# The opening of a three-stage attention and mixture-of-experts kernel: loads on a second queue, first products by terms, weight splits rearranged

## The edit

The small constants, the modality table, its bias, the decay table, the coefficients and the gate weights are loaded from ScalarE's queue at the start; SyncE's queue keeps attention inputs and weights. The first two slices of `mm1` are interleaved term by term, with the low weights last. In the opening the output of chunk 0 comes before the scores of chunks 1 and 2, and `split_x1` on VectorE is done chunk by chunk. GpSimd subtracts four win pieces (0, 1, 4, 5) where it did two; VectorE keeps two (6, 7) inside group 0 where it had four, at other slices, as are the wout pieces. The bias is worked out in the opening, where it was in the last slices of group 0. The state's multiply becomes four `tensor_scalar` operations. Four matmuls whose result is not used run before the first scores.

```diff
         RAT_IN = 16 * 2
-        CONST_LATE_IN = 16 * 4
+        CONST_LATE_IN = 16 * 2
+        BIAS_IN = 16 * 2
...
+        POOL_WIN, VECTOR_WIN = (0, 1, 4, 5), (2, 3, 6, 7)
+        WIN_AT = {1: 6, 3: 7}
+        WOUT_AT = {2: 2, 4: 3, 6: 4, 8: 5, 10: 6, 12: 7}
...
-        def wout_piece_at(f):
-
-            return (f + 3) // 2 if f % 2 and (f + 3) // 2 < WCH else None
...
         @block.sync
...
-            load_first(0, QT, first_qk_in)
-            sp.dma_start(cst[:, soon], const[:, soon]).then_inc(const_in, 16)
-            load_first(0, K_, first_kv_in)
-            load_first(1, QT, first_qk_in)
-            load_first(1, K_, first_kv_in)
-            sp.dma_start(ydecay[:], const[:, CONST_COLS:CONST_COLS + YDECAY_COLS]).then_inc(ydecay_in, 16)
-            for c in range(2, GC):
+            for c in range(GC):
                 load_first(c, QT, first_qk_in)
                 load_first(c, K_, first_kv_in)
...
         @block.tensor
...
+            def mm1_term(f, n, wt, xt):
+                for kk in range(KT):
+                    t = nc.tensor.matmul(bank_h[f % 2][:], wt[:, kk, f * P:(f + 1) * P], xt[:, kk, :],
+                                         start=(n == 0 and kk == 0), stop=(n == 2 and kk == KT - 1))
+                return t
+
+            def mm1_first_two():
+
+                pe.wait_ge(x1_hi_ready, opened(GC))
+                pe.wait_ge(win_hi_done, WCH // 2)
+                for f in range(2):
+                    mm1_term(f, 0, win_hi, x1_hi)
+                pe.wait_ge(x1_lo_ready, opened(GC))
+                for f in range(2):
+                    mm1_term(f, 1, win_hi, x1_lo)
+                pe.wait_ge(win_lo_pool, 2)
+                pe.wait_ge(win_lo_dve, 2)
+                for f in range(2):
+                    mm1_term(f, 2, win_lo, x1_hi).then_inc(h_ready, 1)
...
+            def keep_clock(n):
+
+                pe.wait_ge(zeroed, 1)
+                still = state[:].rearrange("d p e -> d (p e)")
+                for _ in range(n):
+                    nc.tensor.matmul(banks_of(0, GC - 1)[0][:, 0:PAIRS * D], still[:, 0:P], still, start=True, stop=True)
+
+            keep_clock(4)
             pe.wait_ge(opened_all, 1)
-            for piece, c in ((scores, 0), (scores, 1), (output, 0), (scores, 2), (output, 1), (scores, 3), (output, 2),
-                             (output, 3)):
-                piece(0, c)
+            scores(0, 0)
+            output(0, 0)
+            scores(0, 1)
+            scores(0, 2)
+            output(0, 1)
+            scores(0, 3)
+            output(0, 2)
+            output(0, 3)
...
         @block.scalar
...
+            act.dma_start(cst[:, soon], const[:, soon]).then_inc(const_in, 16)
+            act.dma_start(modality_sb[:], modality.bitcast(I32).rearrange("p (t w) -> p t w", w=2)).then_inc(bias_in, 16)
+            act.dma_start(mod_bias_sb[:].rearrange("p m e -> p (m e)"),
+                          mod_bias.rearrange("(o m) e -> o (m e)", o=1).to_broadcast([P, NM * E])).then_inc(bias_in, 16)
+            act.dma_start(ydecay[:], const[:, CONST_COLS:CONST_COLS + YDECAY_COLS]).then_inc(ydecay_in, 16)
...
+            act.dma_start(cst[:, later], const[:, later]).then_inc(const_late_in, 16)
+            act.dma_start(wg[:].rearrange("p k e -> p (k e)"), w_gate).then_inc(const_late_in, 16)
+
+            split_x1(0, [0])
+            split_x1(0, [1])
             split_win(0)
-            split_x1(0, [0])
+            split_x1(0, [2])
             split_win(1)
-            split_x1(0, [1])
             split_win(2)
             split_win(3)
-            split_x1(0, [2])
             split_x1(0, [3])
...
             split_wout(0)
             split_wout(1)
+            split_win(4)
+            split_win(5)
...
         @block.gpsimd
...
-            for i in range(2):
+            for i in POOL_WIN:
                 split_win_low(pool, i, win_lo_pool)
...
         @block.vector
...
-                nc.vector.scalar_tensor_tensor(state[:], state[:], C("keepnext")[:, bass.ds(at(g, GC, c), 1)], decay,
-                                               ALU.mult, ALU.mult).then_inc(state_ready, 1)
+                for j in range(PAIRS):
+                    t = nc.vector.tensor_scalar(state[:, j], state[:, j], C("chunkdecay")[:, j:j + 1],
+                                                C("keepnext")[:, bass.ds(at(g, GC, c), 1)], ALU.mult, ALU.mult)
+                t.then_inc(state_ready, 1)
...
+            mask(0, 0)
+            bias_start()
+            for m in range(NM):
+                bias_of(m)
+            update_state(0, 0)
+            dve.wait_ge(ydecay_in, 16)
+            copy_x1(0, 0)
+            mask(0, 1)
+            mask(0, 2)
+            update_state(0, 1)
+            copy_x1(0, 1)
+            mask(0, 3)
+            split_x1(0, [0])
+            update_state(0, 2)
+            copy_x1(0, 2)
+            split_x1(0, [1])
+            update_state(0, 3)
+            copy_x1(0, 3)
+            split_x1(0, [2, 3])
+            split_win_low(dve, 2, win_lo_dve)
+            split_win_low(dve, 3, win_lo_dve)
+            split_wout_low(dve, 0)
+            split_wout_low(dve, 1)
...
-                    if first and f < WCH // 2:
-                        split_win_low(dve, WCH // 2 + f, win_lo_dve)
-                    if first and wout_piece_at(f) is not None:
-                        split_wout_low(dve, wout_piece_at(f))
-                    if first and f == FT - 6:
-                        bias_start()
-                    if first and f - (FT - 5) in range(NM):
-                        bias_of(f - (FT - 5))
+                    if first and f in WIN_AT:
+                        split_win_low(dve, WIN_AT[f], win_lo_dve)
+                    if first and f in WOUT_AT:
+                        split_wout_low(dve, WOUT_AT[f])
```

More of the change, by code:

```diff
@@ L188, in rational_moe_kernel @@
         const_late_in = sem("const_late_in")
+        bias_in = sem("bias_in")
         rat_in = sem("rat_in")
@@ L425, in load_wout @@
                 sp.dma_start(wout_pieces[i][1], wout_pieces[i][0]).then_inc(wout_in[i], 16)
-            soon = slice(0, CONST["ident"][0])
-            later = slice(CONST["ident"][0], CONST_COLS)
-            load_first(0, QT, first_qk_in)
-            sp.dma_start(cst[:, soon], const[:, soon]).then_inc(const_in, 16)
-            load_first(0, K_, first_kv_in)
-            load_first(1, QT, first_qk_in)
-            load_first(1, K_, first_kv_in)
-            sp.dma_start(ydecay[:], const[:, CONST_COLS:CONST_COLS + YDECAY_COLS]).then_inc(ydecay_in, 16)
-            for c in range(2, GC):
+            for c in range(GC):
                 load_first(c, QT, first_qk_in)
@@ L439, in _ @@
                 load_win(i)
-            sp.dma_start(rat[:, 0:4], rat_a.rearrange("(o n) -> o n", o=1).to_broadcast([P, 4])).then_inc(rat_in, 16)
-            sp.dma_start(rat[:, 4:6], rat_b.rearrange("(o n) -> o n", o=1).to_broadcast([P, 2])).then_inc(rat_in, 16)
             load_wout(0)
@@ L451, in _ @@
                 load_wout(2 * c + 1)
[L452 to L457, removed]
             def load_next(b, c):
@@ L536, in mm1 @@
                     pe.wait_ge(act_done, opened(at(g, FT, f - 1)))
-                if opening and f % (FT // 2) == 0:
-                    pe.wait_ge(win_hi_done, WCH // 2 if f == 0 else WCH)
-                fs = slice(f * P, (f + 1) * P)
+                if opening and f == FT // 2:
+                    pe.wait_ge(win_hi_done, WCH)
                 for n, (wt, xt) in enumerate(((win_hi, x1_hi), (win_lo, x1_hi), (win_hi, x1_lo))):
[L541 to L546, removed]
+                    if wt is win_lo and opening and f == FT // 2:
+                        pe.wait_ge(win_lo_pool, len(POOL_WIN))
+                        pe.wait_ge(win_lo_dve, len(VECTOR_WIN))
+                    if xt is x1_lo and f == 0:
                         pe.wait_ge(x1_lo_ready, opened(at(g, GC, GC)))
-                    for kk in range(KT):
-                        t = nc.tensor.matmul(bank_h[f % 2][:], wt[:, kk, fs], xt[:, kk, :],
-                                             start=(n == 0 and kk == 0), stop=(n == 2 and kk == KT - 1))
+                    t = mm1_term(f, n, wt, xt)
                 t.then_inc(h_ready, 1)
+            def mm1_term(f, n, wt, xt):
[15 more added lines that the diff above has]
+                    mm1_term(f, 2, win_lo, x1_hi).then_inc(h_ready, 1)
             def mm2(g, f):
@@ L590, in router_logits @@
                 t.then_inc(logit_ready, 1)
-            pe.wait_ge(opened_all, 1)
-            for piece, c in ((scores, 0), (scores, 1), (output, 0), (scores, 2), (output, 1), (scores, 3), (output, 2),
-                             (output, 3)):
-                piece(0, c)
+            def keep_clock(n):
[4 more added lines that the diff above has]
+            keep_clock(4)
+            pe.wait_ge(opened_all, 1)
+            scores(0, 0)
[6 more added lines that the diff above has]
```

(35 more changed lines are left out.)

## The computation

```python
def reference(q, k, v, ...):
    # linear attention with decay: 4 batches, 8 heads, 768 steps, head size 64
    for t in range(S):
        state = gamma * state + einsum('bhd,bhe->bhde', k[:, :, t], v[:, :, t])
        y[:, :, t] = scale * einsum('bhd,bhde->bhe', q[:, :, t], state)
    x = y as [3072 tokens, 512]
    # rational feed-forward, w_in 512 x 2048, w_out 2048 x 512
    h = x @ w_in
    g = (a0 + a1*h + a2*h*h + a3*h*h*h) / (1 + |b0|*|h| + |b1|*h*h + 1e-6)
    x = g @ w_out
    # one of 8 experts for each token, w1 512 x 1024, w2 1024 x 512
    logits = x @ w_gate + modality_bias[modality_id]
    e = argmax(logits)
    out = softmax(logits)[e] * (relu(x @ w1[e]) @ w2[e])
```

## The kernel as it stood

| | us |
|---|---|
| time, median of 3 (lowest to highest) | 1084.42 (1083.35 to 1084.75) |
| the profiled execution's own time | 1088.84 |
| its span in the profile | 1087.0 |
| TensorE busy | 1029.1 (95%) |
| VectorE busy | 710.4 (65%) |
| GpSimd busy | 690.8 (64%) |
| ScalarE busy | 535.8 (49%) |

### Its profile

The page is one execution under the profiler, slowest core; times in us unless marked ns, Lnnn a source line. Parts: engine busy times, 40 slices in busy tenths (PEclk is TensorE's granted clock), DMA queues, the critical chain, the costliest instruction groups (busy, mean ns, idle before and its releaser), DMA issues.

```text
span 1087.0 us, 19443 instructions
## 1 busy us (share of the span) xinstructions
PE 1029.1 (95%) x5925; PEld 843.3 (78%) x5926; DVE 710.4 (65%) x745; ACT 535.8 (49%) x850; POOL 690.8 (64%) x505
## 2 busy tenths in 40 slices
PE   5889999999999999999999999579999999999995
PEld 5667778888888888888888887558888888888884
DVE  5899997878777877888788875843534435344221
ACT  2666566557655765485558666122423324334211
POOL 3689779887987898789878999323414234244111
PEclk9899989999999999999999999589999999999998
DMA  9511111121112111211101005235516052450100
GB/s 339 191 40 73 44 39 40 39 73 45 39 39 77 39 39 39 77 39 39 41 36 39 1 1 194 78 110 193 177 42 193 26 193 91 141 193 29 40 28 16
DMA packets 29816, 87.20 MB, mean 80 GB/s; under 512 B 4300, under 2 KB 4428, under 8 KB 27216
## 3 DMA queue, kind: packets, MB, share of 16 engines
q1 hardware_dynamic: 21440, 67.82, 17.6%
q0 software_dynamic: 4880, 12.59, 3.4%
q10 hardware_dynamic: 3456, 6.29, 1.5%
HBM read 76.20 MB, written 13.89 MB: 83 GB/s over the span
## 4 chain that ended last, share of the span: by engine, by line
PE 83%; DVE 8%; POOL 3%; issue 2%; ACT 2%; DMA 1%; SPq 0%; ACTq 0%; DVEq 0%; POOLq 0%
PE bank L549 21%; PE bank L682 15%; PE bank L704 15%; PE bank L559 14%; PE bank L563 7%; DVE work L1076 3%; PE bank L691 2%; PE bank L487 2%; PE bank L518 2%; PE bank L588 1%; PE bank L666 1%; PE bank L514 1%; PE bank L526 1%; POOL work L928 1%; DVE work L1086 1%
## 5 line engine op out<-in xcount | busy, mean ns | idle before, releaser
L1076 DVE RECIPROCAL work<-work 128x256 f32<-128x256 f32 x192 | 328.5, 1731 | 46.4 <-POOL work L928 46.4
L928 POOL TENSOR_TENSOR work<-work 128x512 f32<-128x512 f32 x96 | 143.3, 1492 | 62.6 <-ACT work L762 62.4
L559 PE MATMUL bank<-wout_hi,g_hi 128*128 128x512 f32 x384 | 156.7, 408 | 1.0 <-issue 1.0
L988 POOL DMA_INDIRECT out<-e_y_sb,slot_token x29 | 29.7, 1023 | 192.9 <-ACT e_y_sb L880 191.8
L559 PE MATMUL bank<-wout_lo,g_hi 128*128 128x512 f32 x384 | 151.3, 394 | 0.0
L940 POOL TENSOR_TENSOR g_lo<-work,g_hi 128x512 fp32r<-128x512 f32 x96 | 128.6, 1339 | 23.4 <-ACT g_hi L777 23.4
L777 ACT CAST g_hi<-work 128x512 fp32r<-128x512 f32 x96 | 59.9, 624 | 158.8 <-DVE work L1086 158.8
L933 POOL TENSOR_TENSOR work<-work 128x512 f32<-128x512 f32 x96 | 131.5, 1370 | 8.8 <-ACT work L770 7.6
L936 POOL TENSOR_TENSOR work<-work 128x512 f32<-128x512 f32 x96 | 130.0, 1354 | 7.5
L682 PE MATMUL bank<-w_parts,x_hi 128*128 x464 | 123.3, 398 | 2.9 <-DVE x_lo L1272 2.9
L704 PE MATMUL bank<-w_parts,h_hi 128*128 x464 | 118.1, 396 | 2.3 <-DVE h_lo L1279 2.3
(11 more groups left out here) (147 smaller groups left out, 1698.9 us busy)
## 6 DMA issues: line engine op xcount, KB each, us to landing
raw<-in_moe_w SPq DMA_DIRECT2D x16, 2048.0 KB, 8.5
att<-in_heads SPq DMA_DIRECT2D x20, 1024.0 KB, 4.8
x_scratch<-tile_rows ACTq DMA_DIRECT2D x24, 256.0 KB, 2.2
win_raw<-in_moe_w_in SPq DMA_DIRECT2D x8, 512.0 KB, 11.4
wout_raw<-in_moe_w_out SPq DMA_DIRECT2D x8, 512.0 KB, 13.8
first_att<-in_heads SPq DMA_DIRECT2D x6, 512.0 KB, 9.3
att<-in_heads SPq DMA_DIRECT2D x2, 512.0 KB, 5.6
rows<-x_scratch,slot_token POOLq DMA_INDIRECT x32, 3.4
```

The costliest lines, as they stand in the source:

```text
L559: nc.tensor.matmul(acc[c][:], g_hi[:, f % 2, c * P:(c + 1) * P], wt[:, f, :], start=(f == 0 and n == 0), stop=False)
L928: nc.gpsimd.tensor_tensor(h_den[:, s], h_den[:, s], h_q2[:, s], ALU.add).then_inc(den_ready, 1)
L1076: nc.vector.reciprocal(den, den).then_inc(recip_done, 1)
```

## Timing with the edit

The edit cost 3.5% of the run time.

The changed kernel took 1125.91 us (median; 1123.67 to 1126.26) where the kernel before took 1084.41 us beside it: a ratio of 1.0354, 95% interval 1.0331 to 1.0377, 41.5 us slower. The two profiled executions differ by 34.9 us in their spans; each is an execution of its own, at another place among the times of its kernel.

A forecast was written before the change was run, and what follows sets the result against it. TensorE sets the end from the second matrix stage's first group onwards, but is kept waiting in the opening and that group. Gains 5 + 2.5 + 1 - 1 = 7.5 us at best, 6.5 with half the clock term: 1078.0 us, between 1070 and 1084.

The forecast's parts named there:

- the last term of the sum: First group: the four small state multiplies in place of one cost VectorE about 1 us back.
- The VectorE work taken out of the first group: First group: two win_lo subtractions, some 3 us, and the bias, some 2 us, leave VectorE; x_hi comes 5 us earlier.
- That ends most of the 4.7 us wait: Before the second group: x_hi coming 5 us earlier ends most of TensorE's 4.7 us wait for it.
- The clock: Behind the x_hi wait: without it the slow clock goes; 7 us at 0.65 lose about 2.5 us.
- The opening: Before the first group: shorter state multiply and later low weights, against more loads and a cold clock; given 1 us.
- The strongest way to the other side: Opening and first group: late loads and stalled bias, about 3 us each, and late denominators give 1088 us; slower overall 0.09.

The follow-up runs named there:

- run 47: Not a label of a run: in the changed kernel, over its whole run, 47 of the 96 state multiplies took more than 0.6 us.

## Afterwards

### Why the prediction was wrong

The main cause is one line of the change: the state's multiply, once one operation over 128x256 elements in SBUF, became four over 128x64. With only that line changed in the kernel before, the time rose from 1086.49 to 1128.87 us; with only that line put back in the changed kernel, it was 1086.76 us.

**The step that failed** is the last term of the sum, that the four small multiplies cost VectorE "about 1 us back over the group". Put alone into the kernel before, they cost 42.4 us over the kernel. Two errors lie in it.

- *Size.* I took the four as short operations with a little overhead each. VectorE spent 75.9 us in 96 of them where it had spent 18.9 us in 24. With nothing running on GpSimd, in the opening, four took 0.98 us; in the first group four took 1.14 to 4.33 us, and where the trace was followed, at 321 us, three of the four ended within 0.06 us of the end of a GpSimd operation of 1.3 us. The same four reading PSUM took 0.331 to 0.347 us each, without a wait, and the kernel 1089.77 us. So each of these multiplies on SBUF may wait for the GpSimd operation that runs just then, and once it is done GpSimd's next one has often begun; four operations can pay up to four times where one paid once. Over the run 47 of the 96 took more than 0.6 us, each of them ending within 0.06 us behind the end of a GpSimd operation; of the 24 before, 20 had waited so. The row that would have told this was read beforehand: one multiply of 2.64 us beside a neighbour of 0.48. I read it as a single delay that the change might shrink, without asking what ran on GpSimd then; its subtraction ended 0.3 us before that multiply did.
- *Place.* I charged the multiplies to the first group alone. In the later groups TensorE had been busy all the time and VectorE had a fifth of the time free. But the multiply stands in a chain: behind it come a reciprocal, a product and the copy of the attention output (so at 321 us), and the router's transposes wait for that copy. In the later groups TensorE waited 21.5 us for that copy and 3.8 us for the next rounded input, all of it new, and its matmuls took 6.1 us longer, at a granted clock that fell behind waits. Of the 35.2 us that the feed-forward stage ended later in the profiles, 31.4 us arose there.

The Trainium skill, page "SBUF — State Buffer", section "Who interferes with whom", says that VectorE and GpSimd share a second pair of SBUF ports, that `tensor_scalar` in a two-port mode, and an operation with two SBUF inputs beside a GpSimd operation that reads SBUF, contend for it, and that "Whoever issues first gets the shared pair for the whole instruction; the other **fully blocks** (not throttle)." This case's runs agree: VectorE was busy 59.0 us with 96 two-input operations, 73.7 us with 96 of one input, 26.4 us with 96 that read PSUM. The ports themselves, and the mode in which `tensor_scalar` ran, no row shows.

**The VectorE work taken out of the first group** was forecast to move x_hi, the rounded input of the second group, 5 us forward. It did, and the kernel still gained nothing that can be measured (1086.76 us with the multiply put back, beside 1086.49 before). In that kernel the rounding of x_hi ahead of the second group began at 129.71 us where it had begun at 135.72: 6.0 us earlier. That this is near 5 is partly luck. The bias, taken as about five operations and 2 us, had been eight and 5.9 us: in the kernel before, the three from 127.6 us on ran beside GpSimd and took 4.1 us, where three like them took 0.8 us at 137.3 us. The two subtractions of weight pieces, taken as 3 us, made 3.7 us. Against this stands the later start of the reciprocals, told below. "That ends most of the 4.7 us wait" was the wrong step. Behind x_hi comes x_lo, four subtractions of VectorE, and these now fell into a stretch where GpSimd was never idle: 6.79 us where they had taken 3.58. TensorE waited 5.3 us for x_lo in place of 4.7 us for x_hi. That the subtractions grew for the same reason as the multiplies fits the rows, as each of the four ended 0.55 us after the end of a GpSimd operation; it was not tested by a run of its own. About 1 us of the gain was left at the router's first transposes, less than the times can resolve.

**The clock** was to give back half or all of 2.5 us with that wait. (With half, the forecast gain adds up to 6.25 us and not the 6.5 us stated, a slip of no weight.) As a wait of 5.3 us stayed, the matmuls behind it ran at the lower level again: the granted clock was 0.50 from 139.4 to 144.6 us, where it had been 0.50 from 138.0 to 143.5 us.

**The opening** was given 1 us. With the multiply put back the first large product began at 28.47 us instead of 28.84, so 0.4 us; with the four multiplies it began at 32.64 us, as two of the four sets took 2.58 and 3.11 us there beside GpSimd. That is 3.8 us late, as much as had been lost by the router's first transposes. The idle matmuls, which I expected to end long before the first products, ended at 4.99 us, 0.43 us before the first scores of the changed kernel, whose 16 matmuls took 1.35 us where they had taken 2.08. The first reciprocal came at 39.48 us instead of 37.52 even with the multiply put back: GpSimd's two extra subtractions took 5.85 us, to 37.23, ahead of its first denominator, and that one took 2.27 us instead of 1.29.

**The strongest way to the other side** was named wrongly too: late loads, a stalled bias and late denominators, 1088 us, with the split multiply in none of it. The small loads moved to the front were 0.13 MB (82, 24, 16 and 8 KB) and not 0.3, and the first scores came at 5.42 us where they had come at 5.28. The late denominators are the 2 us of the first reciprocal. The bias is seen, but small: chunk 0's output was done at 10.4 us in the changed kernel and the state's update began at 12.4, behind the bias; with the multiply put back it was 11.8 and 12.6 us. With all of these in it, that kernel took 1086.76 us, so none of them makes the loss.

### What to carry over

Count the SBUF operations of VectorE that run beside a busy GpSimd, not their elements: splitting one into four can make up to four waits, each of up to one GpSimd operation; here 24 operations with 20 waits became 96 with 47. A source in PSUM, where the data are there anyway, took these multiplies out of it. And a single slow instance of an instruction in the trace is to be explained by what ran beside it before that instruction is multiplied; work on an engine that is not full can still stop the full one through the chain behind it.

### What was not expected of the hardware

A `tensor_scalar` over 128x64 took 0.30 to 0.32 us in SBUF with no GpSimd operation beside it (0.98 us for four, which overlap) and 0.33 to 0.35 us from PSUM. Over all 96 from SBUF it took 0.83 us on average and up to 2.36 us in the kernel before with only this line changed. GpSimd is held up as well: its subtractions of 128x1024 took 2.35 us each in the opening of the changed kernel, where VectorE's multiply was the one that waited, and 6.51 us for two while VectorE did subtractions of the same size. Reciprocals in place, the largest work of VectorE, were not touched: 1731 ns on average in every run, while GpSimd worked beside them.
